# Linear attention and two gated layers on one core: the keys are copied to SBUF in strip order by ScalarE, and the key-value product takes both heads in one matmul

### Which function is being tuned?

```python
# q, k, v: (8 batches, 8 heads, 576 positions, 64), float32
kv = np.einsum('bhsd,bhse->bhde', k, v)
out = np.einsum('bhsd,bhde->bhse', q, kv)
rms = np.sqrt(np.mean(out * out, axis=-1, keepdims=True) + 1e-06)
attn = (out / rms * g_norm)
x = attn.transpose(0, 2, 1, 3).reshape(4608, 512)
# first gated layer: w_gate, w_val 512x1536, w_out 1536x512
x = (1.0 / (1.0 + np.exp(-(x @ w_gate)))) * (x @ w_val) @ w_out
# second: w_in 512x2048, w_out 2048x512
h = x @ w_in
y = np.where(h > 0.0, h, np.exp(np.minimum(h, 0.0)) - 1.0) @ w_out
```

### What was edited?

ScalarE copies k of every pair into the order strip, head, column, as VectorE does for q, two pairs ahead; the buffer that held the copied q now holds both, and a semaphore tells TensorE of the copied k. The product of keys and values becomes one matmul per strip, with both heads' 128 weight columns of k and both heads' 128 moving columns of v; it fills the whole 128x128 PSUM block, of which the diagonal blocks are read as before. v is still read where it was loaded.

```diff
-                 ("qs", [SP_, QK, RT, 2, D], F32, buf_at(3)),
+                 ("qk", [SP_, QK, 2, RT, 2, D], F32, buf_at(3)),
...
+        def qk_copy(eng, n, trip, r):
+            eng.wait_ge(s_qkv[n][r % QR], qkv_loaded(trip, r))
+            wait_count(eng, s_kv_ps, trip * RING + r - QK + 1)
+            return qk[:, r % QK, n].rearrange("p t h d -> p h t d"), qkv[:, r % QR, n]
...
-                            mm = pe.transpose(QT[c][:, t * SP_:(t + 1) * SP_], qs[:, r % QK, c * HT + t],
+                            mm = pe.transpose(QT[c][:, t * SP_:(t + 1) * SP_], qk[:, r % QK, 0, c * HT + t],
                                               ident[:, :])
...
-                    for a in (1, 2):
-                        pe.wait_ge(s_qkv[a][r % QR], qkv_loaded(trip, r))
+                    pe.wait_ge(s_k, p + 1)
+                    pe.wait_ge(s_qkv[2][r % QR], qkv_loaded(trip, r))
                     wait_count(pe, s_kv_sb, 2 * p)
                     for t in range(RT):
-                        for h in range(2):
-                            rows = slice(h * D, (h + 1) * D)
-                            mm = pe.matmul(KV[rows, rows], qkv[:, r % QR, 1, h, t, :], qkv[:, r % QR, 2, h, t, :],
-                                           start=(t == 0), stop=(t == RT - 1))
+                        mm = pe.matmul(KV[:, 0:P], qk[:, r % QK, 1, t], qkv[:, r % QR, 2, :, t, :],
+                                       start=(t == 0), stop=(t == RT - 1))
                     mm.then_inc(s_kv_ps, 1)
...
         def _(act):
+            def copy_k(trip, r):
+                dst, src = qk_copy(act, 1, trip, r)
+                act.activation(dst, src, ACT.Copy).then_inc(s_k, 1)
...
                         act.activation(sq_hi[:, (r - LO) % 2, c, :], O[c][:, 0:HN], ACT.Square).then_inc(s_sqhi, 1)
+                if ahead:
+                    copy_k(trip, r + LC)
                 if valid(LM) and ends_batch(r):
                     act.wait_ge(s_ms, p - LM + 1)
...
+            for r in range(LC):
+                copy_k(0, r)
             act.wait_ge(s_const, CONSTANTS)
...
             def copy_q(trip, r):
-                dve.wait_ge(s_qkv[0][r % QR], qkv_loaded(trip, r))
-                wait_count(dve, s_kv_ps, trip * RING + r - QK + 1)
-                dve.tensor_copy(qs[:, r % QK].rearrange("p t h d -> p h t d"), qkv[:, r % QR, 0]).then_inc(s_q, 1)
+                dst, src = qk_copy(dve, 0, trip, r)
+                dve.tensor_copy(dst, src).then_inc(s_q, 1)
```

More of the change, by code:

```diff
@@ L149, in build @@
             (qkv, sq, sq_hi, sq_lo, rinv, r_hi, r_lo, sum_w, spread_w, o, qt, kv, rms, raw_w, tmp_w, out_w, sum_f, spread_f,
-             qs) = view(stack, [
+             qk) = view(stack, [
                  ("qkv", [SP_, QR, 3, 2, RT, D], F32, 12 * KIB),
@@ L235, in build @@
         s_q = sem("s_q_rearranged")
+        s_k = sem("s_k_rearranged")
         s_qt_ps = sem("s_qt_transposed")
```

### Where does the old version spend its time?

How to read it: one execution, slowest core, us unless ns; L and a number is a source line. 1 busy time by engine, 2 the same in 40 slices (tenths; PEclk the granted TensorE clock), 3 DMA queues, 4 the chain that set the end, 5 groups by cost and what they waited for, 6 DMA issues and landing times.

```text
span 1698.7 us, 27990 instructions
## 1 busy us (share of the span) xinstructions
PE 1639.0 (96%) x10920; PEld 1613.1 (95%) x10920; DVE 1198.8 (71%) x1429; ACT 819.1 (48%) x1251; POOL 181.7 (11%) x185
## 2 busy tenths in 40 slices
PE   6996999999999999999999999999999899999999
PEld 5776999999999999999999999999999799999999
DVE  5777888887588754777777666776765676766764
ACT  6664555554455443444444444554454444444443
POOL 6564222220022100000000000000000000000000
PEclk9998999999999999999999999999999999999999
DMA  9993488878788456554333754423329833333341
GB/s 279 283 293 130 161 309 314 311 292 318 257 302 313 175 180 228 206 226 142 137 137 140 284 193 140 149 105 138 139 103 347 300 128 125 125 124 125 133 145 55
DMA packets 194745, 339.35 MB, mean 200 GB/s; under 512 B 13376, under 2 KB 149568, under 8 KB 194624
## 3 DMA queue, kind: packets, MB, share of 16 engines
q1 hardware_dynamic: 194624, 337.69, 56.6%
HBM read 191.89 MB, written 145.75 MB: 199 GB/s over the span
## 4 chain that ended last, share of the span: by engine, by line
PE 75%; DVE 6%; ACT 4%; issue 4%; DMA 2%; SPq 1%; POOL 0%; ACTq 0%; DVEq 0%; POOLq 0%
PE pair L898 38%; PE pair L963 21%; PE pair L931 15%; DVE s L1393 3%; DVE e L1498 2%; ACT e L1187 1%; DMA u_elu<-s 1%; ACT s L1206 1%; ACT e L1223 1%; ACT e L1218 1%; DMA wreg<-weight_items 1%; DMA weight_items<-out_w 0%; ACT s L1197 0%; ACT ring L1083 0%; SPq L493 0%
## 5 line engine op out<-in xcount | busy, mean ns | idle before, releaser
L898 PE MATMUL pair<-ring,wreg 128*128 128x384 f32 x5040 | 887.7, 337 | 25.5 <-ACT s L1206 15.5
L898 PEld LDWEIGHTS pair<-ring,wreg 128*128 128x128 f32 x5040 | 879.7, 189 | 32.6 <-ACT s L1206 20.9
L963 PE MATMUL pair<-wreg,ring 128*128 128x256 f32 x3024 | 364.8, 284 | 6.6 <-DMA wreg<-weight_items 6.6
L963 PEld LDWEIGHTS pair<-wreg,ring 128*128 128x128 f32 x3024 | 364.6, 193 | 6.8 <-DMA wreg<-weight_items 6.8
L1393 DVE TENSOR_TENSOR s<-s,pair 128x768 f32<-128x768 f32 (+1 forms) x252 | 210.7, 836 | 179.4 <-PE pair L898 144.3
L931 PE MATMUL pair<-ring,wreg 128*128 128x384 f32 x1512 | 262.2, 334 | 0.0
L931 PEld LDWEIGHTS pair<-ring,wreg 128*128 128x128 f32 x1512 | 262.1, 188 | 0.0
L1317 DVE TENSOR_TENSOR ring<-raw,ring 128x1024 fp32r<-128x1024 f32 (+1 forms) x162 | 180.7, 1134 | 112.3 <-ACT ring L1093 97.3
L1187 ACT ACTIVATE e<-e 128x768 f32<-128x768 f32 x72 | 61.0, 847 | 185.9 <-DVE e L1498 185.9
L1093 ACT ACTIVATE ring<-raw 128x1024 fp32r<-128x1024 f32 x108 | 111.8, 1051 | 55.7 <-DVE raw L1351 41.3
L1317 DVE TENSOR_TENSOR ring<-sum,ring 128x768 fp32r<-128x768 f32 (+1 forms) x90 | 92.3, 1038 | 30.2 <-ACT ring L1093 13.5
(11 more groups left out here) (98 smaller groups left out, 1475.5 us busy)
## 6 DMA issues: line engine op xcount, KB each, us to landing
wreg<-weight_items SPq DMA_DIRECT2D x98, 512.0 KB, 6.8
raw<-u_elu SPq DMA_DIRECT2D x36, 1024.0 KB, 7.4
u_gated<-ub SPq DMA_DIRECT2D x144, 192.0 KB, 2.8
u_elu<-s SPq DMA_DIRECT2D x72, 384.0 KB, 2.4
weight_items<-out_w SPq DMA_DIRECT2D x50, 512.0 KB, 4.6
weight_items<-out_x SPq DMA_DIRECT2D x48, 512.0 KB, 4.7
x_raw<-x_attention SPq DMA_DIRECT2D x48, 384.0 KB, 5.2
raw_k<-u_gated SPq DMA_DIRECT2D x6, 2304.0 KB, 8.4
```

The source lines that it names most:

```text
L898: mm = pe.matmul(dst[:, g, 0:NT], w[:, a, cols], ring[:, slot, b, kt, :], start=(i in STARTS and kt == a == b == 0), stop=(kt == 1 and a = ...
L963: mm = pe.matmul(dst[:, 0, 0:256], s[:, b, 2 * c + kt, :], w[:, a, cols], start=(i in STARTS and c == kt == a == b == 0), stop=(c == 3 and ...
```

### How fast was the old version?

| what | value |
|---|---|
| median of 3 runs | 1704.89 us (1700.83 to 1705.64) |
| the profiled execution's own time | 1700.83 us |
| its span | 1698.7 us |
| PE busy | 1639.0 us (96%) |
| DVE busy | 1198.8 us (71%) |
| ACT busy | 819.1 us (48%) |
| POOL busy | 181.7 us (11%) |
| last transposes of attention start at | 132.6 us |
| loads of k in 60 to 120 us, issue to landing | 5.2 us (median) |

### What was predicted before the run?

TensorE was taken as nearest to a limit in attention, with the DMA engines near theirs, and as the bound of the dense layers. 1704.9 us plus 9.5 (8.5 for matmuls, 1 for copies) gave 1714.4 us, range 1703 to 1725.

### What happened to the run time?

New time over old: 1.0080, so slower.

The changed kernel takes 1717.84 us (median of 4 runs, 1716.82 to 1718.13) against 1704.35 us before: 13.5 us more, a ratio of 1.0080 with a 95% interval of 1.0067 to 1.0092. Its profiled execution took 1718.92 us, the span is 1716.8 us.

The account below looks back on a forecast made before the run.

Parts of the forecast that it names:

- the sum of 9.5 us: Whole kernel: 8.5 us for the longer products of keys and values plus 1 us for ScalarE's copies, added to 1704.9 us.
- the matmuls' part in attention: Product of keys and values: a pair grows by 0.1 to 0.5 us, taken as 0.27, or 8.5 us over 32 pairs.
- The larger matmuls take longer than the small ones: Product of keys and values: 12 records of 128 columns at about 118 ns, 1.4 us a pair, 0.5 us more.
- TensorE's idle time takes up part of the longer block: Attention: idle time takes at most 0.4 us a pair of the growth, mostly in the step waiting for the reciprocal.
- The change acts only in attention: Only the first 145 us or so change; the TensorE-bound dense layers start later by whatever attention loses.
- ScalarE's copy costs 1 us: ScalarE in attention: 0.84 us a pair fits into 1.35 us idle; 1 us added for waits and the start.
- both risks: ScalarE: copies may wait for k ahead of the root and next copies; the two first hold up work at the start.
- The way to the other side: Product of keys and values: if 38 ns is per record, halving saves up to 0.3 us a pair, about 1697 us.

### Why was the prediction right in its direction and size, and wrong in its parts?

The forecast was 1714.4 us with a range of 1703 to 1725 us; measured were 1717.84 us, 13.5 us more than before. Two causes of the loss are shown, the larger matmuls (about 8 us: with them alone the kernel took 1711.98 us) and the place of ScalarE's copies (5 to 7 us: moved to another place in its queue, they cost 1.2 us). That the sum of 9.5 us came within 4 us of the truth is partly luck: the matmuls' part in attention was put too high (8.5 us for about 5), and the copies' (1 us) and the dense layers' (nothing) too low.

**The larger matmuls take longer than the small ones: right, and shown.** It was forecast that the two heads' small matmuls run partly side by side because they lie in different column halves of the array, and that one matmul for both heads gives this up: 1.4 us a pair instead of 0.92. Measured were 1.53 us. With the small matmuls only reordered, so that neighbours share a column half, the same 24 records spread from 30.3 to 52.5 ns apart in the mean and the block from 0.92 to 1.43 us. (The forecast had 38 ns where 30.3 is right, because it divided the whole block, with the last record's way through the array, by 24.) Within one half a record of 64 columns follows the last by 58 ns, 0.91 ns a column, as was worked out beforehand (59 ns), and the large matmuls' spacing of (1.53 - 0.275) / 11 = 114 ns is 0.89 ns a column: the block's time goes by moving columns, not by the count of instructions. The large matmul does twice the needed work, since two of its four 64x64 blocks are thrown away. The Trainium skill, in TensorEngine Tiling (Array Packing), Key Properties, says that different tiles of the array can load weights and multiply in parallel; the 30.3 ns against 52.5 ns agree with that. The Trainium skill's same page, in Available Configurations, lists two tiles of 128 rows by 64 columns. In Instruction Overhead the same page of the Trainium skill has a matmul of one column as slow as one of 60; no run here has fewer than 64 columns, so none shows it.

**TensorE's idle time takes up part of the longer block: right in kind, but the term was too large, and a second saving was missed.** The block was forecast to grow by 0.5 us, which is right (0.52 us to the start of the next matmul), and 0.27 us a pair, 8.5 us in all, were put down for attention after idle time. In the steady part four pairs went from 16.09 to 16.74 us, 0.16 us a pair, about 5 us. The long step that waits for the reciprocal did not grow, as forecast. But a step without a wait for the reciprocal (one pair each, 3.57 us before) grew by only 0.33 us, and not because of idle time, for none shows in it before or after. The large matmuls save about 0.2 us of time around the block: the block follows the start of the transposes by 0.49 instead of 0.58 us, and the product with the transposed q takes 0.76 instead of 0.86 us to the start of the next one. With the small matmuls reordered these 0.2 us are still paid, and there the same step grew by 0.52 us, the whole growth of the block, and four pairs took 17.1 us. That is why they ended attention 8.0 us later and the large matmuls alone only 4.0 us later, although the large block is the longer one. What TensorE does in these 0.2 us was not tested.

**The change acts only in attention: this step is not borne out.** The dense layers were expected to start later and to cost nothing more. With the large matmuls alone (no copy) the kernel took 8.2 us more; its profile shows 4.0 us at the first matmul of the dense layers and 5.7 us behind it. All five profiles with large matmuls have the dense layers at 1558.9 to 1560.9 us, and the five with small ones at 1553.3 to 1558.0 us. What separates the two kinds lies in the gate and value products of the first gated layer (from their first matmul to the first of the layer's output product): 543.6 to 545.9 us with small matmuls, 546.8 to 548.6 us with large ones, about 3 us. There TensorE waits 1.1 to 3.0 us for ScalarE's snapshots (its copies of the partial products out of PSUM) in the profiles with large matmuls, and 0 to 0.4 us in the others; what moves these waits was not tested. Behind it the two kinds cannot be told apart (1009.3 to 1013.2 us and 1011.0 to 1013.0 us), and the profile of before is the fastest of all there. So 2 to 3 us of the 5.7 us go with the large matmuls, and the rest is within the scatter of single executions.

**ScalarE's copy costs 1 us: this step failed.** It was argued that 0.84 us of copying fits into 1.35 us of idle time a pair. It does: with all 32 copies made, but each placed behind the copies of the transposed q and one pair ahead, the kernel takes 1705.7 us, 1.2 us over the kernel before with an interval that reaches it. What costs is the place. Two pairs ahead, the copy asks for a k whose load was issued only one step, about 4 us, earlier. The loads of k land after 5.1 us in the median and 8.1 us at most (24 to 140 us of the changed kernel); one took 7.3 us, and that step lasted 6.47 us where its like took 4.09 us. ScalarE ran nothing else while that copy waited 3.14 us, so everything behind it waited too: the root, the next copies of transposes, and through them TensorE and the issue of the next loads. In three of the five profiles with the copies two pairs ahead TensorE's idle time was moreover followed by a few microseconds at the lower granted clock (0.50, 1.2 GHz), and the step there took 1.6 to 2.3 us more than the same step elsewhere. The copies alone, in that place, cost 8.1 us, and in the other place 1.2 us, which is clear of the scatter of the runs. How the difference is shared is less sure. Moving the two first ones, which hold up ScalarE's casts of constants at the start by waits of 8.91 and 2.37 us, gave back 2.3 to 2.5 us, and moving the others as well another 3.4 to 4.4 us (1716.2 to 1712.8 us with the large matmuls, and from 5.6 to 1.2 us over the kernel before with the small ones). The prediction named both risks, the wait for k and the two first copies, and priced them together at 1 us. VectorE's copy of q shows why the row misled: it stands equally far ahead, but late in VectorE's step and on the load that is issued first, so hardly a wait for q shows from 24 us on (0.9 us before).

**The way to the other side**, that the spacing is a cost of each record and halving the records would save up to 0.3 us a pair, is excluded by the reordered small matmuls: 52.5 ns a record at the same size instead of 30.3 ns. (By the forecast's own numbers, twelve records at 38 ns, it would have been 0.46 us a pair.)

### What carries over to other kernels?

Merging two matmuls that use different column halves of the array into one twice as wide is no saving when the wide one computes blocks that nobody reads: here the block took 0.52 us more, and about 0.2 us saved around it did not make up for that. Look at the spacing of the records, not at their count, and at the starts of their neighbours, and test side-by-side running by reordering the same instructions. Free time on an engine pays for a new instruction only where the instruction can start at once: compare the time from the load's issue to the instruction's place in the queue with the slowest landing, not the median, and put it behind work that others wait for. At the start of a kernel a wait for a load delays all that stands behind it in the queue; here the first product with the transposed q began 6.7 us late. Placing the first copies elsewhere took 5.5 us of this away and about 2.3 us from the kernel's time.

### What did the runs show of the hardware?

- Fp32 matmuls with 64 weight columns that alternate between the column halves follow each other at 30.3 ns a record of 64 moving columns in the mean: two start 6 to 8 ns apart, and the next two 58 ns later. In one column half every record takes the 58 ns, and with 128 weight and 128 moving columns it is 114 ns. An fp32 matmul shows as two such records.
- A block of matmuls with 64 weight columns among matmuls with 128 costs about 0.2 us around it: the block follows its neighbour's start by 0.58 instead of 0.49 us, and the product behind it takes 0.86 instead of 0.76 us.
- An engine that is off the limit by busy time (ScalarE, 14 to 16 us busy of 20) still set the pace through waits: a single k that took 7.3 us to land made one step 6.47 us long, where its like took 4.09 us.
- In one profile TensorE's granted clock fell from 1.00 to 0.50 (1.2 GHz) at 93 us, after the engine had idled 0.80 us before 90.26 us and 0.91 us before 92.68 us, and the step took 6.58 us instead of 4.96 us.
- The end of attention in one profile does not give the kernel's time. The reordered small matmuls ended attention 8.0 us later and the kernel took 4.5 us more, while the large matmuls alone ended it 4.0 us later and cost 8.2 us. Of the difference 2 to 3 us lie in the first products of the dense layers, and why stays open; for the rest, single profiles lie up to 4.1 us from their medians.
